# Fused window attention and two expert layers: a third group's queries and keys sent ahead, exponentials and weight splits moved between steps

## The chip, the cores and the metric

The kernel runs on one NeuronCore of one Trainium2 chip. The core has TensorE (PE, matrix products), VectorE (DVE), ScalarE (ACT), GpSimd (POOL) and SyncE (SP, which here issues all transfers). Each works through a queue of its own in order, and they meet only at semaphores. The metric is device time in microseconds (us); less is better. Before: a median of 633.1 us.

## The reference

Three stages in a row, cut here to what matters:

```python
# window attention: 2 batches, 8 heads, 576 positions, head size 64, window 64
scores = 0.125 * q @ k.T;  scores = where(0 <= i - j < 64, scores, -1e9)
attn = exp(scores - max); attn = attn / (attn.sum() + 1e-9);  x = attn @ v
x = x as (1152 tokens, 512)
# first layer, 512 -> 2048 -> 512
h = x @ w_in;  x = (maximum(h, 0) + log1p(exp(-abs(h)))) @ w_out
# four gated expert layers, 512 -> 1024 -> 512 each
p = domain_probs / (sum + 1e-9);  out = sum over e of p[:, e] * (maximum(x @ w1[e], 0) @ w2[e])
```

## The kernel before, in words

**Precision by splitting.** Every operand of a large product is split into a rounded high part and the low remainder, and a product is three passes: high by high, high by low, low by high. A weight is split twice: the high part is a copy (`wa_hi`, `wb_hi`, done by ACT or DVE), the low part a subtraction (`wa_lo`, `wb_lo`, done by DVE or POOL) that needs the high part. `wa` is w_in, in eight pieces f for each half of its columns, `wb` is w_out likewise. On POOL one piece is subtracted in two halves (`up_low_half`, `down_low_half`), and only the second half raises the semaphore.

**Attention** is worked in 24 units of 192 queries by two heads. A unit u passes six stations: scores on PE (line 969), mask and row maximum on DVE (`masked_scores`, line 660), three exponentials with row sums on ACT (`softmax_exp`, line 475), reciprocal of the row sums on DVE (`row_inverse`, lines 669 and 671) and the multiplication by it (`normalise_first` on DVE, line 676, or `normalise` on POOL, line 417), transposition on PE (line 982) and its copy on ACT (`copy_pT`, line 484), and the weighing of the values on PE (line 995). ACT then makes the high part of the result (`x_high`, line 491) and DVE the low one (`x_low`, line 684). Two units make a group: its queries, keys and values are one block of 1024 KB, and go as one transfer or as two (queries and keys 640 KB, values 384 KB). `SPLIT_GROUPS` is the number of groups whose scores wait for a semaphore of their own; the others' scores wait for the whole block.

**The prelude** runs units 0 to 9 through these stations, one after another (loop over j), while the first pieces of w_in are split. `FIRST_SPLIT` says after which j DVE rounds which piece.

**The steps.** Then 48 steps k follow, one for each piece f of w_in and chunk of 384 tokens. PE does in step k: the up product of piece k (line 1008, 12 matmuls; in steps 0 and 1 half of them is done already), the transposition of unit k+8 (ahead of the up product for k < 3, behind it later), the scores of unit k+10, from step 3 on the down product of step k-3 (line 1028, 12 matmuls), and the weighing of unit k+8. ACT and DVE compute the softplus of the up product on the way: `absolute`, `exponential`, `logarithm` on ACT (lines 499, 504, 511), `rounded`, `relu_ln`, `activation` on DVE (lines 692, 698, 706), and `lost` on POOL (line 424), on which `activation` waits; `hidden_high` (ACT, line 516) waits on `activation`. `LATE_SPLIT` says in which step ACT and DVE split which remaining piece of w_in.

The down product of step 0 is the first work of PE that reads `wb`: it waits for piece 0 of `wb_hi` and `wb_lo`. In the kernel before, ACT makes that high part just ahead of step 0 and POOL the low part ahead of its step loop.

Behind the 48 steps stand eight half experts of 14 products and nine token tiles each, which the change does not touch. All orders are written out by hand, by these loops and tables.

Of the kernel before, what the change touches and what calls it, by code (L numbers as in the profile page):

```python
# [21 lines left out]
FT = FB // P  # L22
# [9 lines left out]
N_WARM = 8  # L32
SLOTS = 3
EARLY = 2
SPLIT_GROUPS = 2
Q_COLS = 2 * 3 * P
K_COLS = 2 * (UNIT + WIN)
UNIT_QK = 3 * P + UNIT + WIN
# [4 lines left out]
STEPS = NB1 * NCH * FT  # L43
N_UNITS = NCH * UPC
SCORED = 10
# [9 lines left out]
def two_stage_mlp_after_window_attention(nc, units, w_in, w_out, probs, w1, w2, out):  # L55
    ctx = ExitStack()
    with ctx:
# [231 lines left out]

        FIRST_SPLIT = {3: 0, 4: 1, 5: 2, 6: 3, 9: 4}
        LATE_SPLIT = {1: 5, 3: 6, 4: 7}

        def f32(ap):
            return ap.bitcast(F32)
# [11 lines left out]
        def _(sp):  # L308
# [12 lines left out]
            def first_values(g):  # L321
                sp.dma_start(slots[g][:, QK:SLOT], units[g][:, QK:SLOT]).then_inc(unit_landed[g], 16)  # L322
# [23 lines left out]
            sp.dma_start(slots[0][:, UNIT_QK:2 * UNIT_QK], units[0][:, UNIT_QK:2 * UNIT_QK]).then_inc(scores_landed[0], 16)  # L346
            first_queries_keys(1)
            first_values(0)
            first_values(1)
            attention_inputs(2)  # L350
            up_weights(0, up_in(0), (0,))
            attention_inputs(3)
            up_weights(0, up_in(0), (1,))
# [36 lines left out]
        @block.gpsimd  # L390
        def _(pool):
            steps = [0]

            def step(ins):

                steps[0] += 1
                ins.then_inc(consts, 1)
                pool.wait_ge(consts, steps[0])

            step(pool.memset(mask[:, :, :], 0.0))  # L400
            step(pool.memset(ident[:, :], 0.0))

            for h in range(2):
                m = mask[WIN * h:WIN * h + WIN, :, :]
                step(pool.affine_select(out=m, in_=m, compare_op=ALU.is_gt, fill=NEG, base=0,
                                        pattern=[[0, 2], [1, P]], channel_multiplier=-1))
                step(pool.affine_select(out=m, in_=m, compare_op=ALU.is_ge, fill=NEG, base=WIN,
                                        pattern=[[0, 2], [-1, P]], channel_multiplier=1))
            step(pool.memset(mask[:, 0, 0:WIN], NEG))
            step(pool.affine_select(out=ident[:, :], in_=ident[:, :], compare_op=ALU.not_equal, fill=1.0, base=0,  # L410
                                    pattern=[[-1, P]], channel_multiplier=1))
            assert steps[0] == N_CONSTS

            def normalise(u):
                pool.wait_ge(rinv_done, u + 1)
                p = prob[:, u % 3, :, :]
                pool.tensor_tensor(p, p, rinv[:, u % 3, :].rearrange("p (w o) -> p w o", o=1).to_broadcast([P, 3, P]),
                                   ALU.mult).then_inc(norm_done, 1)

            def lost(n, f):  # L420

                s, i = f % 2, h_count(n, f)
                pool.wait_ge(rnd_done, i)
                pool.tensor_tensor(sp_c[:, s, :], sp_e[:, s, :], sp_c[:, s, :], ALU.subtract).then_inc(lost_done, 1)  # L424

            def up_low_half(f, half):
                ks = slice(2 * half, 2 * half + 2)
                low = pool.tensor_tensor(wa[1][:, f, ks, :], raw_a[:, f // 2 % 2, ks, P * (f % 2):P * (f % 2) + P],
                                         f32(wa[0][:, f, ks, :]), ALU.subtract)
                if half == 1:  # L430
                    low.then_inc(wa_lo, 1)

            def down_low_half(half):
                cols = slice(DM // 2 * half, DM // 2 * half + DM // 2)
                low = pool.tensor_tensor(wb[1][:, 0, cols], raw_b[:, 0, 0, cols], f32(wb[0][:, 0, cols]), ALU.subtract)
                if half == 1:
                    low.then_inc(wb_lo, 1)

            for i in range(len(FIRST_SPLIT) - 1):
                pool.wait_ge(wa_hi, i + 1)  # L440
                up_low_half(i // 2, i % 2)
            for i, unit in zip(range(len(FIRST_SPLIT) - 1, 2 * len(FIRST_SPLIT)), (7, 8, 8, 9, 9, 9)):
                pool.wait_ge(norm_done, unit + 1)
                if i == 8:
                    pool.wait_ge(wb_hi, 1)
                    down_low_half(0)
                    down_low_half(1)
                    pool.wait_ge(wa_hi, 5)
                up_low_half(i // 2, i % 2)
            for k in range(STEPS):  # L450
                lost(k // FT, k % FT)
                if 0 < k < N_UNITS - SCORED:
                    normalise(k + SCORED)

        @block.scalar
        def _(act):
# [108 lines left out]
            for j in range(SCORED):  # L565
                if j >= 3:
                    x_high(j - 3)
                if j >= 2:
                    copy_pT(j - 2)
                if j == SCORED - 1:  # L570
                    x_high(UPC - 1)
                softmax_exp(j)
            split_down(0, 0)
            for k in range(STEPS):
                n, f = k // FT, k % FT
                if k < LAG:
                    copy_pT(k + WEIGHED)
                absolute(n, f)
                if LAG <= k < N_UNITS - WEIGHED:
                    copy_pT(k + WEIGHED)  # L580
                exponential(n, f)
                if k > 0:
                    hidden_high((k - 1) // FT, (k - 1) % FT)
                logarithm(n, f)
                if k < LAG:
                    x_high(k + WEIGHED)
                if k < N_UNITS - SCORED:
                    softmax_exp(k + SCORED)
                if LAG <= k < N_UNITS - WEIGHED:
                    x_high(k + WEIGHED)  # L590
                if k in LATE_SPLIT:
                    act.wait_ge(wa_hi, LATE_SPLIT[k])
                    split_up(0, LATE_SPLIT[k])
                if 0 < k - LAG + 1 < FT:
                    split_down(0, k - LAG + 1)
                if n == NCH - 1:
                    split_up(1, f)
                if 0 <= k - (NCH - 1) * FT - LAG - 1 < FT:
                    split_down(1, k - (NCH - 1) * FT - LAG - 1)
                if k in B_STEPS:  # L600
                    b_high(B_STEPS[k])
                if n == NB1 * NCH - 1:
                    a_high(f // 4, f % 4)
# [36 lines left out]
        def _(dve):  # L640
# [214 lines left out]
            for k in range(STEPS):  # L855
# [3 lines left out]
                if k < LAG:  # L859
                    rounded(n, f)  # L860
                    if k > 0:
                        hidden_low((k - 1) // FT, (k - 1) % FT)
                    relu_ln(n, f)
                    x_low(k + WEIGHED)
                    row_inverse(k + SCORED)
                    if k == 0:
                        normalise_first(SCORED)
                else:
                    rounded(n, f)
                    hidden_low((k - 1) // FT, (k - 1) % FT)  # L870
# [3 lines left out]
                    if k + WEIGHED < N_UNITS:  # L874
                        x_low(k + WEIGHED)
                activation(n, f)
                if n >= 1 and f == LAG - 1:
                    for t in range(KT):
                        first_out(n - 1, t)
# [306 lines left out]
```

## Time and profile before

| | us |
|---|---|
| median of three runs (633.09 to 633.54) | 633.1 |
| the profiled execution | 633.1 |
| its span, first to last instruction | 631.3 |
| busy in it: PE | 622.5 |
| DVE | 388.4 |
| ACT | 276.3 |
| POOL | 87.1 |

All times of the trace are counted from the start of the span. The profiled execution took 633.1 us in all, 1.8 us more than its span. A share of busy time is an average over the whole; the waits of PE all lie in particular places, which the rows below show.

### The profile page before, as it was taken

What the parts mean: (1) busy time and instruction counts of PE and PEld (TensorE: products, weight loads), DVE (VectorE), ACT (ScalarE), POOL (GpSimd) and SP (SyncE); (2) the same over time, 40 slices, a digit from 0 to 9 for tenths busy, and PEclk for the clock granted to TensorE, in tenths of its full rate; (3) what the DMA queues carried; (4) which work ended last, traced back from release to release, by engine and by line L of the source; (5) the groups of instructions that cost most, each with busy time, mean ns of one, the idle gap of its engine ahead of it and who ended that gap; (6) DMA issues with size and microseconds to landing.
All of it is one profiled execution on the core that took longest, in us unless ns stands there. A gap on an engine that the chain in (4) does not pass through costs nothing.

```text
span 631.3 us, 10131 instructions
## 1 busy us (share of the span) xinstructions
PE 622.5 (99%) x3880; PEld 578.8 (92%) x3880; DVE 388.4 (62%) x868; ACT 276.3 (44%) x635; POOL 87.1 (14%) x85
## 2 busy tenths in 40 slices
PE   8989999999999999999999999999999999999997
PEld 7889999999999999998998988988988988988986
DVE  5887665577646588887267277276276376376342
ACT  5887765556545465552342342332332432432410
POOL 2553333323332332000000000000000000000000
PEclk9999999999999999999999999999999999999999
DMA  8905130023200011023103103003003004000012
GB/s 325 385 26 200 69 134 1 33 101 134 67 2 0 2 34 34 1 67 101 35 0 101 34 1 103 31 1 108 27 1 124 11 1 132 3 0 1 2 51 100
DMA packets 11584, 40.78 MB, mean 65 GB/s; under 512 B 2320, under 2 KB 2320, under 8 KB 10256
## 3 DMA queue, kind: packets, MB, share of 16 engines
q1 hardware_dynamic: 11536, 40.13, 18.0%
q8 instruction: 31, 0.51, 0.4%
q14 instruction: 17, 0.14, 0.1%
HBM read 37.77 MB, written 2.36 MB: 64 GB/s over the span
## 4 chain that ended last, share of the span: by engine, by line
PE 95%; DVE 2%; DMA 1%; ACT 1%; issue 0%; SPq 0%
PE banks L1072 31%; PE banks L1059 28%; PE banks L1008 16%; PE banks L1028 16%; PE banks L969 2%; DMA unit_in<-in_units 1%; PE banks L995 1%; PE banks L982 1%; DVE prob L676 1%; DVE prob L660 0%; ACT prob L475 0%; DVE xy_lo L684 0%; DVE wa_hi L834 0%; DVE rinv L671 0%; SPq L322 0%
## 5 line engine op out<-in xcount | busy, mean ns | idle before, releaser
L1072 PE MATMUL banks<-wb_hi,ehid_hi 128*128 128x512 f32 x288 | 112.1, 389 | 0.0
L1072 PE MATMUL banks<-wb_lo,ehid_hi 128*128 128x512 f32 x288 | 112.1, 389 | 0.0
L1072 PE MATMUL banks<-wb_hi,ehid_lo 128*128 128x512 f32 x288 | 112.0, 389 | 0.0
L424 POOL TENSOR_TENSOR sp_c<-sp_e,sp_c 128x384 f32<-128x384 f32 x48 | 64.1, 1336 | 135.4 <-DVE sp_c L692 135.4
L826 DVE SCALAR_TENSOR_TENSOR part<-banks,gate,part 128x512 f32<-128x512 f32 x63 | 47.3, 751 | 55.9 <-PE banks L1072 55.9
L1059 PE MATMUL banks<-T_lo,aop_hi 128*128 128x288 f32 x256 | 75.6, 295 | 0.0
L1059 PE MATMUL banks<-T_hi,aop_lo 128*128 128x288 f32 x256 | 75.6, 295 | 0.0
L1059 PE MATMUL banks<-T_hi,aop_hi 128*128 128x288 f32 x256 | 75.3, 294 | 0.0
L1008 PE MATMUL banks<-xy_hi,wa_hi 128*128 128x384 f32 x192 | 66.3, 345 | 0.0
L1028 PE MATMUL banks<-hid_hi,wb_hi 128*128 128x384 f32 x192 | 65.8, 343 | 0.1
L1072 PEld LDWEIGHTS banks<-wb_hi,ehid_lo 128*128 128x128 f32 x288 | 54.1, 188 | 11.3
L1028 PE MATMUL banks<-hid_hi,wb_lo 128*128 128x384 f32 x192 | 64.3, 335 | 0.0
L1028 PE MATMUL banks<-hid_lo,wb_hi 128*128 128x384 f32 x192 | 64.3, 335 | 0.0
L1008 PE MATMUL banks<-xy_hi,wa_lo 128*128 128x384 f32 x192 | 64.2, 335 | 0.0
L1008 PE MATMUL banks<-xy_lo,wa_hi 128*128 128x384 f32 x192 | 64.2, 334 | 0.0
L1072 PEld LDWEIGHTS banks<-wb_hi,ehid_hi 128*128 128x128 f32 x288 | 54.1, 188 | 11.0
L1072 PEld LDWEIGHTS banks<-wb_lo,ehid_hi 128*128 128x128 f32 x288 | 54.1, 188 | 10.9
L499 ACT ACTIVATE sp_e<-banks 128x384 f32<-128x384 f32 x48 | 23.5, 489 | 76.1 <-PE banks L1008 76.1
L1059 PE MATMUL banks<-B_hi,aop_lo 128*128 128x288 f32 x192 | 56.7, 295 | 0.0
L1059 PE MATMUL banks<-B_lo,aop_hi 128*128 128x288 f32 x192 | 56.6, 295 | 0.0
L1059 PE MATMUL banks<-B_hi,aop_hi 128*128 128x288 f32 x192 | 56.4, 294 | 0.0
L547 ACT ACTIVATE kept<-banks 128x576 f32<-128x576 f32 x16 | 10.4, 650 | 90.9 <-PE banks L1059 90.9
(98 smaller groups left out, 1235.3 us busy)
## 6 DMA issues: line engine op xcount, KB each, us to landing
unit_in<-in_units SPq DMA_DIRECT2D x8, 1024.0 KB, 7.5
raw_a<-in_w SPq DMA_DIRECT2D x16, 512.0 KB, 3.3
raw_b<-in_w SPq DMA_DIRECT2D x16, 512.0 KB, 3.3
raw_a<-in_w_in SPq DMA_DIRECT2D x8, 512.0 KB, 5.5
raw_b<-in_w_out SPq DMA_DIRECT2D x8, 512.0 KB, 4.1
out_dram<-part SPq DMA_DIRECT2D x9, 256.0 KB, 2.0
part<-in_units SPq DMA_DIRECT2D x2, 1024.0 KB, 12.8
unit_in<-in_units SPq DMA_DIRECT2D x2, 384.0 KB, 6.5
```

The source lines that it names most:

```text
L424: pool.tensor_tensor(sp_c[:, s, :], sp_e[:, s, :], sp_c[:, s, :], ALU.subtract).then_inc(lost_done, 1)
L499: act.activation(sp_e[:, s, :], up_bank(i - 1)[:, 0:CH], ACT.Abs).then_inc(abs_done, 1)
L547: act.activation(kept[i][:, :, :], Z[i], ACT.Copy).then_inc(p1_copied, 1)
L676: m = dve.tensor_scalar(prob[:, u % 3, w, :], prob[:, u % 3, w, :], rinv[:, u % 3, w:w + 1], None, ALU.mult)
L826: dve.scalar_tensor_tensor(out=acc[:, T, :], in0=TOKEN_BANKS[T], scalar=gate[:, T, e:e + 1], in1=acc[:, T, :], op0=ALU.mult, op1=ALU.add). ...
L969: m = pe.matmul(score_bank(u)[:, P * w:P * w + P], q_slots[s][:, u % 2, w, :], k_slots[s][:, u % 2, WIN * w:WIN * w + P], start=True, stop ...
L982: m = pe.transpose(pT_bank(u)[:, P * w:P * w + P], prob[:, u % 3, w, :], ident[:, :])
L995: m = pe.matmul(o_bank(u)[D * h:D * h + D, WIN * w:WIN * w + WIN], v_slots[s][:, w, c:c + D], probT[:, u % 2, w, WIN * h:WIN * h + WIN], s ...
L1008: m = pe.matmul(bank[:, 0:CH], wa[a][:, f, k, :], xy[x][:, c, k, :], start=(k == 0 and i == 0), stop=(k == KT - 1 and i == 2))
L1028: m = pe.matmul(sums[t][:, 0:CH], wb[a][:, f, P * t:P * t + P], hid[x][:, f, :], start=(f == 0 and i == 0), stop=(f == FT - 1 and i == 2))
L1059: m = pe.matmul(into[:, s, :], aop[a][:, i, row, k, :], bop[name][b][:, k, HC * s:HC * s + HC], start=(fresh and k == 0 and j == 0), stop= ...
L1072: m = pe.matmul(TOKEN_BANKS[T], ehid[x][:, i, P * T:P * T + P], wb[a][:, f, :], start=(i == 0 and j == 0), stop=(i == 3 and j == 2))
```

## The change

Four things are moved.

1. The queries and keys of group 2 (units 4 and 5) become a transfer of their own, ahead of the values of group 1; the values of group 2 follow those. `SPLIT_GROUPS` goes from 2 to 3, so the scores of units 4 and 5 wait for the queries and keys alone.
2. On ACT the exponentials of unit 9 go ahead of `x_high(7)`, and those of unit 10 ahead of the logarithm of step 0. The multiplication of unit 10 goes from DVE to POOL, behind `lost` of step 0; DVE's `row_inverse(10)` goes ahead of `relu_ln`.
3. Piece 4 of w_in: its high part goes from DVE's j = 9 to the end of DVE's step 0, its low part (two halves on POOL) from ahead of POOL's steps to the end of step 1. Pieces 5, 6 and 7 go from steps 1, 3 and 4 to steps 3, 4 and 5.
4. Piece 0 of w_out: its high part goes on ACT from ahead of step 0 to the end of step 1, its low part (two halves on POOL) from ahead of the steps to the end of step 2.

The diff:

```diff
--- before.py
+++ after.py
@@ -32,7 +32,7 @@
 N_WARM = 8
 SLOTS = 3
 EARLY = 2
-SPLIT_GROUPS = 2
+SPLIT_GROUPS = 3
 Q_COLS = 2 * 3 * P
 K_COLS = 2 * (UNIT + WIN)
 UNIT_QK = 3 * P + UNIT + WIN
@@ -289,8 +289,8 @@
 
 
 
-        FIRST_SPLIT = {3: 0, 4: 1, 5: 2, 6: 3, 9: 4}
-        LATE_SPLIT = {1: 5, 3: 6, 4: 7}
+        FIRST_SPLIT = {3: 0, 4: 1, 5: 2, 6: 3}
+        LATE_SPLIT = {3: 5, 4: 6, 5: 7}
 
         def f32(ap):
             return ap.bitcast(F32)
@@ -346,8 +346,9 @@
             sp.dma_start(slots[0][:, UNIT_QK:2 * UNIT_QK], units[0][:, UNIT_QK:2 * UNIT_QK]).then_inc(scores_landed[0], 16)
             first_queries_keys(1)
             first_values(0)
+            first_queries_keys(2)
             first_values(1)
-            attention_inputs(2)
+            first_values(2)
             up_weights(0, up_in(0), (0,))
             attention_inputs(3)
             up_weights(0, up_in(0), (1,))
@@ -436,21 +437,24 @@
                 if half == 1:
                     low.then_inc(wb_lo, 1)
 
-            for i in range(len(FIRST_SPLIT) - 1):
+            for i in range(len(FIRST_SPLIT)):
                 pool.wait_ge(wa_hi, i + 1)
                 up_low_half(i // 2, i % 2)
-            for i, unit in zip(range(len(FIRST_SPLIT) - 1, 2 * len(FIRST_SPLIT)), (7, 8, 8, 9, 9, 9)):
+            for i, unit in zip(range(len(FIRST_SPLIT), 2 * len(FIRST_SPLIT)), (7, 8, 8, 9)):
                 pool.wait_ge(norm_done, unit + 1)
-                if i == 8:
+                up_low_half(i // 2, i % 2)
+            for k in range(STEPS):
+                lost(k // FT, k % FT)
+                if k < N_UNITS - SCORED:
+                    normalise(k + SCORED)
+                if k == 1:
+                    pool.wait_ge(wa_hi, len(FIRST_SPLIT) + 1)
+                    up_low_half(len(FIRST_SPLIT), 0)
+                    up_low_half(len(FIRST_SPLIT), 1)
+                if k == 2:
                     pool.wait_ge(wb_hi, 1)
                     down_low_half(0)
                     down_low_half(1)
-                    pool.wait_ge(wa_hi, 5)
-                up_low_half(i // 2, i % 2)
-            for k in range(STEPS):
-                lost(k // FT, k % FT)
-                if 0 < k < N_UNITS - SCORED:
-                    normalise(k + SCORED)
 
         @block.scalar
         def _(act):
@@ -567,10 +571,9 @@
                     x_high(j - 3)
                 if j >= 2:
                     copy_pT(j - 2)
+                softmax_exp(j)
                 if j == SCORED - 1:
                     x_high(UPC - 1)
-                softmax_exp(j)
-            split_down(0, 0)
             for k in range(STEPS):
                 n, f = k // FT, k % FT
                 if k < LAG:
@@ -581,11 +584,15 @@
                 exponential(n, f)
                 if k > 0:
                     hidden_high((k - 1) // FT, (k - 1) % FT)
+                if k == 0:
+                    softmax_exp(SCORED)
                 logarithm(n, f)
                 if k < LAG:
                     x_high(k + WEIGHED)
-                if k < N_UNITS - SCORED:
+                if 0 < k < N_UNITS - SCORED:
                     softmax_exp(k + SCORED)
+                if k == 1:
+                    split_down(0, 0)
                 if LAG <= k < N_UNITS - WEIGHED:
                     x_high(k + WEIGHED)
                 if k in LATE_SPLIT:
@@ -860,11 +867,12 @@
                     rounded(n, f)
                     if k > 0:
                         hidden_low((k - 1) // FT, (k - 1) % FT)
+                    if k == 0:
+                        row_inverse(SCORED)
                     relu_ln(n, f)
                     x_low(k + WEIGHED)
-                    row_inverse(k + SCORED)
-                    if k == 0:
-                        normalise_first(SCORED)
+                    if k > 0:
+                        row_inverse(k + SCORED)
                 else:
                     rounded(n, f)
                     hidden_low((k - 1) // FT, (k - 1) % FT)
@@ -874,6 +882,8 @@
                     if k + WEIGHED < N_UNITS:
                         x_low(k + WEIGHED)
                 activation(n, f)
+                if k == 0:
+                    up_high(len(FIRST_SPLIT))
                 if n >= 1 and f == LAG - 1:
                     for t in range(KT):
                         first_out(n - 1, t)
```

POOL, from the last pieces of w_in that it splits ahead of the steps to its step 3. `sp_c` is written by `lost`, `prob` by the multiplication of a unit, `wa_lo` by a half of a w_in piece, `wb_lo` by a half of piece 0 of w_out. Before:

```order
L428 TENSOR_TENSOR wa_lo<-raw_a,wa_hi 128x256 [waits norm_done] x4
L435 TENSOR_TENSOR wb_lo<-raw_b,wb_hi 128x256 [waits wb_hi,norm_done]
L435 TENSOR_TENSOR wb_lo<-raw_b,wb_hi 128x256
L428 TENSOR_TENSOR wa_lo<-raw_a,wa_hi 128x256 [waits wa_hi]
L428 TENSOR_TENSOR wa_lo<-raw_a,wa_hi 128x256 [waits norm_done]
L424 TENSOR_TENSOR sp_c<-sp_e,sp_c 128x384 [waits rnd_done] x2
L417 TENSOR_TENSOR prob<-prob,rinv 128x384 [waits rinv_done]
L424 TENSOR_TENSOR sp_c<-sp_e,sp_c 128x384 [waits rnd_done]
L417 TENSOR_TENSOR prob<-prob,rinv 128x384 [waits rinv_done]
```

Now, on the same engine over the same stretch:

```order
L429 TENSOR_TENSOR wa_lo<-raw_a,wa_hi 128x256 [waits norm_done] x4
L425 TENSOR_TENSOR sp_c<-sp_e,sp_c 128x384 [waits rnd_done]
L418 TENSOR_TENSOR prob<-prob,rinv 128x384 [waits rinv_done]
L425 TENSOR_TENSOR sp_c<-sp_e,sp_c 128x384 [waits rnd_done]
L418 TENSOR_TENSOR prob<-prob,rinv 128x384 [waits rinv_done]
L429 TENSOR_TENSOR wa_lo<-raw_a,wa_hi 128x256 [waits wa_hi]
L429 TENSOR_TENSOR wa_lo<-raw_a,wa_hi 128x256
L425 TENSOR_TENSOR sp_c<-sp_e,sp_c 128x384 [waits rnd_done]
L418 TENSOR_TENSOR prob<-prob,rinv 128x384 [waits rinv_done]
L436 TENSOR_TENSOR wb_lo<-raw_b,wb_hi 128x256 [waits wb_hi]
L436 TENSOR_TENSOR wb_lo<-raw_b,wb_hi 128x256
```

The two halves of `wb_lo` stood ahead of all `sp_c` and now stand behind the third `sp_c` and the third `prob`, which is that of unit 12.

ACT, from the last unit of the prelude to the middle of step 1 (`prob,rowsum` are a unit's exponentials, `sp_e` and `sp_l` the softplus, `probT` the copied transposition). Before:

```order
L491 ACTIVATE xy_hi<-banks 128x192 [waits pv_done]
L475 ACTIVATE prob,rowsum<-prob,negmax 128x128 [waits negmax_done]
L475 ACTIVATE prob,rowsum<-prob,negmax 128x128 x2
L467 ACTIVATE wb_hi<-raw_b 128x512 [waits raw_b_in0]
L484 ACTIVATE probT<-banks 128x384 [waits pv_done,pT_done]
L499 ACTIVATE sp_e<-banks 128x384 [waits up_done]
L504 ACTIVATE sp_e<-sp_e 128x384 [waits abs_done]
L511 ACTIVATE sp_l<-sp_e 128x384 [waits e_done]
L491 ACTIVATE xy_hi<-banks 128x192 [waits pv_done]
L475 ACTIVATE prob,rowsum<-prob,negmax 128x128 [waits negmax_done]
L475 ACTIVATE prob,rowsum<-prob,negmax 128x128 x2
L484 ACTIVATE probT<-banks 128x384 [waits pv_done,pT_done]
```

Now:

```order
L479 ACTIVATE prob,rowsum<-prob,negmax 128x128 [waits negmax_done]
L479 ACTIVATE prob,rowsum<-prob,negmax 128x128 x2
L495 ACTIVATE xy_hi<-banks 128x192 [waits pv_done]
L488 ACTIVATE probT<-banks 128x384 [waits pv_done,pT_done]
L503 ACTIVATE sp_e<-banks 128x384 [waits up_done]
L508 ACTIVATE sp_e<-sp_e 128x384 [waits abs_done]
L479 ACTIVATE prob,rowsum<-prob,negmax 128x128 [waits negmax_done]
L479 ACTIVATE prob,rowsum<-prob,negmax 128x128 x2
L515 ACTIVATE sp_l<-sp_e 128x384 [waits e_done]
L495 ACTIVATE xy_hi<-banks 128x192 [waits pv_done]
L488 ACTIVATE probT<-banks 128x384 [waits pv_done,pT_done]
L503 ACTIVATE sp_e<-banks 128x384 [waits up_done]
```

The exponentials of unit 9 stand ahead of `x_high(7)`, those of unit 10 ahead of the logarithm, and the copy of `wb_hi` between the two is gone (it stands behind the exponentials of unit 11 now).

SP, its first transfers. Before:

```order
L345 DMA unit_in<-in_units 128x640
L346 DMA unit_in<-in_units 128x640
L319 DMA unit_in<-in_units 128x1280
L322 DMA unit_in<-in_units 128x768 x2
L314 DMA unit_in<-in_units 128x2048
L330 DMA raw_a<-in_w_in 128x1024
```

Now:

```order
L345 DMA unit_in<-in_units 128x640
L346 DMA unit_in<-in_units 128x640
L319 DMA unit_in<-in_units 128x1280
L322 DMA unit_in<-in_units 128x768
L319 DMA unit_in<-in_units 128x1280
L322 DMA unit_in<-in_units 128x768 x2
L330 DMA raw_a<-in_w_in 128x1024
```

The block of group 2 (2048 columns) has become 1280 and 768 columns, and the 1280 have passed the values of group 1. PE's order is the same in both kernels.

## Rows read from the trace of the kernel before

**Rows 1.** The page: busy time, share, instructions; granted TensorE clock in forty slices.

```profile
PE 622.5 (99%) x3880; PEld 578.8 (92%) x3880; DVE 388.4 (62%) x868; ACT 276.3 (44%) x635; POOL 87.1 (14%) x85
PEclk9999999999999999999999999999999999999999
```

**Rows 2.** Busy time by stretch: length, each engine's busy us, clock, DMA share, GB/s.

```profile
31.00:33.40 2.40, 1.22 (x18) 0.92 (x17) 2.02 (x6) 1.55 (x5) 2.16 (x3) 1.00 0.66 225
...
150.00:300.00 150.00, 149.96 (x869) 144.95 (x868) 106.88 (x206) 74.53 (x153) 33.09 (x24) 1.00 0.13 43
```

**Rows 3.** Issue of group 4's transfer (start, us), and its size and landing.

```profile
5.73 0.44 SPq L314 DMA_DIRECT2D part<-in_units  x1
...
part<-in_units SPq DMA_DIRECT2D x1, 1024.0 KB, 14.3
```

**Rows 4.** Timeline of PE, prelude: start, us, line, operation, count [idle before, releaser].

```profile
7.47 0.94 PE L969 MATMUL banks<-unit_in 128*128 128x128 f32 x6 [0.44 <-DMA unit_in<-in_units]
...
11.91 0.94 PE L969 MATMUL banks<-unit_in 128*128 128x128 f32 x6 [0.53 <-DMA unit_in<-in_units]
...
20.05 0.94 PE L969 MATMUL banks<-part 128*128 128x128 f32 x6
...
21.64 0.55 PE L982 MATMUL banks<-ident,prob 128*128 128x128 f32 x3 [0.15 <-DVE prob L676]
```

**Rows 5.** Timeline of PE, steps 0 to 3.

```profile
28.11 0.83 PE L969 MATMUL banks<-unit_in 128*128 128x128 f32 x6
...
33.49 0.55 PE L982 MATMUL banks<-ident,prob 128*128 128x128 f32 x3 [1.17 <-DVE prob L676]
...
37.24 0.57 PE L995 MATMUL banks<-probT,unit_in 128*64 128x64 f32 x12 [0.44 <-issue]
...
40.84 0.42 PE L1028 MATMUL banks<-hid_hi,wb_hi 128*128 128x384 f32 x1
```

**Rows 6.** Timeline of DVE, prelude and steps 0 to 2.

```profile
12.89 0.29 DVE L660 CUSTOM_DVE_ANT_0 prob<-banks,mask 128x128 f32<-128x128 f32 x1 [0.42 <-PE banks L969]
...
29.41 0.29 DVE L660 CUSTOM_DVE_ANT_0 prob<-banks,mask 128x128 f32<-128x128 f32 x1
...
31.79 1.65 DVE L676 TENSOR_SCALAR prob<-prob,rinv 128x128 f32<-128x128 f32 x3
...
40.38 0.24 DVE L669 TENSOR_SCALAR rowsum<-rowsum 128x3 f32<-128x3 f32 x1
```

**Rows 7.** Timeline of ACT, steps 0 to 3.

```profile
29.39 0.53 ACT L511 ACTIVATE sp_l<-sp_e 128x384 f32<-128x384 f32 x1
...
30.03 0.39 ACT L475 ACTIVATE prob<-prob,negmax 128x128 f32<-128x128 f32 x1
...
32.06 0.52 ACT L504 ACTIVATE sp_e<-sp_e 128x384 f32<-128x384 f32 x1
33.94 0.53 ACT L516 ACTIVATE hid_hi<-sp_l 128x384 fp32r<-128x384 f32 x1 [1.35 <-DVE sp_l L706]
34.37 0.51 ACT L511 ACTIVATE sp_l<-sp_e 128x384 f32<-128x384 f32 x1
...
40.20 0.46 ACT L499 ACTIVATE sp_e<-banks 128x384 f32<-128x384 f32 x1
```

**Rows 8.** Timeline of POOL, steps 0 to 2.

```profile
29.28 1.55 POOL L435 TENSOR_TENSOR wb_lo<-raw_b,wb_hi 128x256 fp32r<-128x256 f32 x2
30.79 1.41 POOL L428 TENSOR_TENSOR wa_lo<-raw_a,wa_hi 128x256 fp32r<-128x256 f32 x2
32.16 0.99 POOL L424 TENSOR_TENSOR sp_c<-sp_e,sp_c 128x384 f32<-128x384 f32 x1
34.89 1.26 POOL L424 TENSOR_TENSOR sp_c<-sp_e,sp_c 128x384 f32<-128x384 f32 x1 [1.73 <-DVE sp_c L692]
36.74 1.06 POOL L417 TENSOR_TENSOR prob<-prob,rinv 128x384 f32<-128x384 f32 x1 [0.59 <-DVE rinv L671]
...
40.91 1.07 POOL L417 TENSOR_TENSOR prob<-prob,rinv 128x384 f32<-128x384 f32 x1 [0.31 <-DVE rinv L671]
```

## The prediction

> **What bounds the kernel now.** The page comes first: PE is busy for 622.5 of 631.3 us, and the granted clock is 1.00 (the level of 2.4 GHz) in every slice [rows 1]. So only PE's idle time can be won, 8.8 us in all. The windows tell where it lies: from 150 to 300 us PE idles 0.04 us, while between 31.0 and 33.4 it works 1.22 of 2.40 [rows 2]. The down product of step 0 starts at 40.84 [rows 5], and behind it the steps run wall to wall. A gain or a loss ahead of it therefore reaches the end whole, and the question is when that down product starts in the changed kernel. The timelines up to there show four waits that the change touches: 0.53 us for group 2's block at 11.91, 0.15 for DVE at 21.64 [rows 4], 1.17 for the multiplied unit 10 at 33.49, and 0.44 at 37.24 for the copy of unit 10 [rows 5]. That copy stands on ACT's queue, and ACT had waited 1.35 us for `activation(0)` [rows 7], since `lost(0)` ran on POOL only at 32.16, behind two halves of w_out and two of w_in [rows 8].
>
> **Part 1, the transfer.** The queries and keys of group 1 end PE's wait at 7.47, and group 2's block ends it at 11.91 [rows 4]: 384, 384 and 1024 KB in 4.4 us. The new transfer is in after the first 384 and its own 640, 1024 of these 1792 KB, so at 7.5 + 2.5 = 10.0. PE, which had idled 0.53 us, then runs the scores of unit 4 at 11.4 or sooner. DVE binds next: it had idled 0.42 us before the mask of unit 4 [rows 6], and its chain moves forward by that 0.4, perhaps 0.5. The values of group 1 come later, 0.9 us behind the new transfer at 10.9, and those of group 2 at 11.9; units 2 and 4 are weighed only behind the scores of units 5 and 7, so nobody waits. But the transfers of groups 3 and 4 have the same bytes ahead of them as before. Group 4 is issued at 5.73 and lands 14.3 us later [rows 3], at 20.03, and PE's scores of unit 8 start at 20.05 [rows 4]: they can't move. From there to the transposition of unit 6 PE has only the weighing of unit 5 and the 0.15 us of idling. So of DVE's 0.4 PE gets 0.2 (bounds: 0, if the smaller packets delay group 4 by as much; 0.5, if its landing isn't what held the scores). One more issue of 0.44 us on SP costs nothing, as the transfers lag their issues by 14 us there.
>
> **Part 2, unit 10.** With PE 0.2 us earlier, the scores of unit 10 start at 27.91 [rows 5], and their masks, which ended at 29.41 + 0.29 = 29.70 [rows 6], end at 29.50. ACT is idle then, as neither the w_out split nor the logarithm stands ahead: the exponentials of unit 10 start at 29.54 instead of 30.03 [rows 7]. DVE was ready to multiply 1.76 us behind that start (31.79, [rows 6]), so its reciprocals are done at 31.3; `lost(0)` has long run on an empty POOL, and POOL's multiplication at 1.06 [rows 8] ends at 32.4, where DVE took 1.65 beside a busy POOL [rows 6] and ended at 33.44. PE transposes unit 10 at 32.4, 1.1 us earlier. ACT's queue goes on: from the start of the exponentials through copy and absolute to `exponential(1)` 2.03 (30.03 to 32.06), to which logarithm and `x_high` add 0.64 (29.39 to 30.03), and 0.43 to the next instruction of that size (33.94 to 34.37). That is 3.10: `hidden_high(0)` starts at 32.64 instead of 33.94, 1.30 us earlier, and `activation(0)` is ready for it. From there to `absolute(3)` ACT has the same queue as before, 6.26 us (33.94 to 40.20) [rows 7]: a split of w_in is replaced by one of w_out, of the same size. The copy and the weighing of unit 10 thus also come 1.3 earlier, and PE would reach the down product of step 0 at 40.84 - 1.30 = 39.5.
>
> **Part 3, the w_in pieces.** Piece 4 costs DVE one rounding in step 0 and POOL 1.41 in step 1 [rows 8]. The multiplication of unit 11 moves with ACT's chain and ends at 36.74 - 1.30 + 1.06 = 36.5 [rows 8], the halves at 37.9; the up product that needs them is that of step 4, behind the down product. Covered by 4 us. `lost(2)` stands behind the halves and takes up to 1.26 [rows 8]: done by 39.2. Pieces 5 to 7 are split two steps ahead of use: nothing. DVE no longer splits piece 5 in step 1, which wasn't on the path.
>
> **Part 4, piece 0 of w_out, decides.** Its low part is what the down product of step 0 waits for. Before, POOL had it at 29.28 + 1.55 = 30.83 [rows 8], ten us ahead of 40.84: the cover was complete. Now it stands behind the multiplication of unit 12, and that one started at 40.91 [rows 8], already later than the down product. Link by link: ACT's exponentials of unit 12 come 1.30 earlier, DVE's sums at 39.08 instead of 40.38 [rows 6], POOL's multiplication at 39.61 instead of 40.91 (`lost(2)` is done). It takes 1.07, the two halves took 1.55 [rows 8], and PE starts some 0.1 behind its releaser: 39.61 + 1.07 + 1.55 + 0.1 = 42.33. Lower bound: the halves at the 1.41 of two w_in halves and PE's gain of part 1 at 0.5, 41.9. Upper bound: `hidden_low` and `rounded` of DVE run beside the halves; `lost` took 0.99 and 1.26 in two places, 0.27 apart [rows 8], so two such delays, and one for DVE's own link, give 43.1. PE waits from 39.5 to 42.3, 2.8 us, and starts the down product 1.5 us later than before. Behind it all keeps its distance: the weighing of unit 11, its `x_high` and the splits of step 3 follow that product. What parts 1 and 2 won has gone into the wait.
>
> The sum: 42.33 - 40.84 = 1.5 on the profiled 633.1, which is also the median: **634.6 us**, 1.0024 of before. About 0.2% (1.3 us) is what a measurement of this kernel can tell from no change, so the forecast lies just above that.
>
> **A rule weighed.** DVE's three multiplications took 1.65 us for unit 10 while POOL worked beside them [rows 6]. The Trainium skill says in "SBUF — State Buffer", section "Who interferes with whom", that VectorE and GpSimd share a port pair as an exclusive lock, and the one that issues second is blocked until the first is done. By that rule the moved multiplication frees the two of each other in step 0, and step 2 puts three POOL instructions beside DVE's `rounded` and `hidden_low`; if each of these came first, the sum would go to its upper bound. The trace agrees on the stretching (1.26 against 0.99) and doesn't say who came first.
>
> **The rivals.**
>
> - *The cover holds.* If POOL ended the halves before 39.4, the down product would start at 39.5 and the whole gain reach the end: 633.1 - 1.3 = 631.8, faster. It is a gain at all once the halves end before 40.74. For that the multiplication of unit 12 would have to start at 38.1, 1.5 us ahead of my sum, and ACT's queue from 33.94 to 40.20 has nothing to give. For it speaks only that the waits of DVE and ACT in steps 1 and 2 could be read wrongly. 0.08.
> - *The wait eats the gain, and little more.* The same mechanism, with the start between 41.0 and 42.1: PE's gain of part 1 at 0.5, DVE's chain quicker by some tenths. 633.3 to 634.3, no measurable change. 0.34.
> - *Crowding on POOL.* The halves stretched by DVE up to the bound: 43.1, 635.4. Part of the slower side.
> - *The clock.* A wait of 2.8 us is longer than any of these rows; if the granted clock fell to its lower level (1.2 GHz) for as long, half of 2.8 would be lost, 1.4 more: 636.0. Against it: 1.00 even where PE worked 1.22 of 2.40 [rows 2]. 0.05. The Trainium skill, "TensorE: Matmul & The Clock Gate", section "Why this matters for your kernels", warns of idle gaps between bursts as the cause of such a fall; no row here shows one.
> - *The transfer does nothing.* If group 4 comes later by 0.2, part 1 vanishes and all moves by 0.2: 634.8, inside the forecast.
>
> **How the numbers follow.** Forecast with crowding (start between 42.1 and 43.1, 634.4 to 635.4) 0.52, no measurable change 0.34, gain 0.08, clock or something longer 0.06. Slower by over 0.2%: 0.58; within: 0.34; faster: 0.08. The range leaves out the gain, the clock and the edges: 632.9 to 635.7.
>
> **What would show it.** The scores of unit 4 at 11.4 or sooner, those of unit 8 still near 20.05 and the transposition of unit 6 near 21.4 confirm part 1. The transposition of unit 10 near 32.4 and `hidden_high(0)` near 32.6 with nearly no wait confirm part 2. A new wait of PE at the down product's first row, some 2.8 us, released by POOL's `wb_lo`, confirms part 4; without it the forecast is wrong. If that wait is there and the time still falls, PE had waits in the later steps that I took for none.

## The result and the profile after

| | us |
|---|---|
| kernel before, median of six runs (633.09 to 634.21) | 633.31 |
| changed kernel, median of six runs (636.39 to 637.76) | 636.64 |
| ratio, with its 95% interval | 1.0054 [1.0043, 1.0065] |
| profiled execution of the changed kernel | 636.44 |
| its span (before: 631.3) | 634.7 |

The changed kernel is 3.3 us slower. The forecast was 634.6 with a range up to 635.7, so the sign was right and the time lies outside the range.

The page answers to [rows 1]. PE's busy time is nearly the same, its instructions are the same, and one slice of the granted clock is no longer full:

```profile
PE 622.9 (98%) x3880; PEld 579.6 (91%) x3880; DVE 387.2 (61%) x865; ACT 276.5 (44%) x635; POOL 88.0 (14%) x86
PEclk9989999999999999999999999999999999999999
```

The timeline of PE, prelude and steps 0 to 3 (start, us, line, operation, count, idle before and releaser), answers to [rows 4, 5]. The first four rows are the scores of units 2, 4, 6 and 8; the row at 42.82 is the first matmul of the down product of step 0. Dots stand for rows left out.

```profile
7.58 0.94 PE L979 MATMUL banks<-unit_in 128*128 128x128 f32 x6 [1.25 <-DMA unit_in<-in_units]
...
10.77 0.83 PE L979 MATMUL banks<-unit_in 128*128 128x128 f32 x6
...
15.87 0.94 PE L979 MATMUL banks<-part 128*128 128x128 f32 x6 [1.34 <-DMA part<-in_units]
...
20.23 0.94 PE L979 MATMUL banks<-part 128*128 128x128 f32 x6 [0.78 <-DMA part<-in_units]
...
21.59 0.55 PE L992 MATMUL banks<-ident,prob 128*128 128x128 f32 x3
...
31.97 0.57 PE L1005 MATMUL banks<-probT,part 128*64 128x64 f32 x12 [0.46 <-issue]
32.47 0.55 PE L992 MATMUL banks<-ident,prob 128*128 128x128 f32 x3
...
36.01 0.57 PE L1005 MATMUL banks<-probT,unit_in 128*64 128x64 f32 x12 [0.23 <-issue]
...
39.02 0.83 PE L979 MATMUL banks<-unit_in 128*128 128x128 f32 x6
42.82 0.66 PE L1038 MATMUL banks<-hid_hi,wb_hi 128*128 128x384 f32 x1 [2.96 <-POOL wb_lo L436]
43.27 0.52 PE L1038 MATMUL banks<-hid_lo,wb_hi 128*128 128x384 f32 x1
...
46.51 0.57 PE L1005 MATMUL banks<-probT,unit_in 128*64 128x64 f32 x12
```

Up to 39.02 PE is 1.2 us ahead of before (36.01 against 37.24 [rows 5]); the 1.17 us of idling ahead of the transposition of unit 10 are gone. Then it waits 2.96 us for POOL's `wb_lo`, which no row of before had, and starts the down product at 42.82 instead of 40.84: 1.98 us late. The first matmuls of that product take 0.66 and 0.52 us, where in before the first took 0.42 [rows 5] and the others 0.33 to 0.35. So the twelve take 46.51 - 42.82 = 3.69 us. In before, where the product began at 40.84, the weighing behind it began at 43.13 (the row below), after 2.29. That is 1.40 more, and 1.98 + 1.40 = 3.38 is the whole difference of the spans (634.7 - 631.3 = 3.4).

The windows of PE say what the 1.40 is (stretch, length, busy us and count, granted clock, DMA share, GB/s). First the changed kernel:

```profile
42.00:42.50 0.50, 0.00 (x0) 1.00 0.00 0
42.50:43.00 0.50, 0.18 (x1) 0.55 0.00 0
43.00:46.00 3.00, 3.00 (x10) 0.51 0.00 0
46.00:46.50 0.50, 0.50 (x4) 1.00 0.12 33
```

The clock is granted at its full level while PE waits, falls to half (1.2 instead of 2.4 GHz) as the work resumes, and is back at 46.0. At half speed 3 us of work hold 1.5 us' worth. The same view of before shows 1.00 over its down product, and its timeline the weighing behind it:

```profile
40.50:43.00 2.50, 2.50 (x18) 1.00 0.01 3
```

```profile
43.13 0.39 PE L995 MATMUL banks<-probT,unit_in 128*64 128x64 f32 x5
```

The Trainium skill ("TensorE: Matmul & The Clock Gate", section "Why this matters for your kernels") warns of just such a fall behind an idle gap between bursts. The trace agrees here: the gap is 2.96 us and the price 1.40.

The end of the chain of work that leads to the start, in order of time (start, us, what):

```profile
39.44 0.19 DVE rinv L678
39.62 0.07 issue
39.69 1.07 POOL prob L418
40.76 1.81 POOL wb_lo L436 x2
42.57 0.25 issue
42.82 3.77 PE banks L1038 x12
```

Ahead of these links the chain runs through DVE: its `hidden_low` of step 1 starts at 37.42 and takes 1.09 us, beside the two halves of piece 4 of w_in that part 3 put on POOL at 36.55.

### The profile page after: what moved, and what is told of

It is laid out like the page before. It is cut to its first block, busy times and chain, and to the rows that moved or that the text cites. A ratio compares the mean times of both kernels' runs of the same rounds, so it can differ in the third digit from the quotient of the medians.

```text
span 634.7 us, 10129 instructions
## 1 busy us (share of the span) xinstructions
PE 622.9 (98%) x3880; PEld 579.6 (91%) x3880; DVE 387.2 (61%) x865; ACT 276.5 (44%) x635; POOL 88.0 (14%) x86
## 3 DMA queue, kind: packets, MB, share of 16 engines
HBM read 37.77 MB, written 2.36 MB: 63 GB/s over the span
## 4 chain that ended last, share of the span: by engine, by line
PE 94%; DMA 2%; ACT 1%; SPq 1%; DVE 1%; POOL 0%; issue 0%; ACTq 0%
PE banks L1082 31%; PE banks L1069 28%; PE banks L1038 16%; PE banks L1018 15%; DMA part<-in_units 2%; PE banks L979 1%; PE banks L1005 1%; PE banks L992 1%; ACT prob L479 0%; POOL wb_lo L436 0%; SPq L322 0%; POOL prob L418 0%; ACT sp_e L508 0%; DVE hid_lo L718 0%; SPq L330 0%
```

## The experiments

Every time below is a median with the kernel before run on the same chip. "PE starts" is the start of the down product of step 0.

**Part 4 undone.** The low part of piece 0 of w_out goes back ahead of the steps.

```diff
+            pool.wait_ge(wb_hi, 1)
+            down_low_half(0)
+            down_low_half(1)
             for k in range(STEPS):
...
-                if k == 2:
-                    pool.wait_ge(wb_hi, 1)
-                    down_low_half(0)
-                    down_low_half(1)
...
+            split_down(0, 0)
             for k in range(STEPS):
...
-                if k == 1:
-                    split_down(0, 0)
```

> The changed kernel with part 4 alone undone: piece 0 of w_out is split as in the kernel before (high part on ACT ahead of step 0, low part on POOL ahead of lost(0)); parts 1 to 3 stay. Theory A (the wait for the low part of w_out, and the clock fall right behind it, are the whole loss): PE reaches the down product of step 0 at about 39.6 with no wait, against 42.82 in the changed kernel and 40.84 before; granted clock 1.00 throughout; 633.3 - 1.25 = 632.1 us. Rival B (the clock falls for some other reason, such as idling in the prelude): a stretch at the lower level shows here too and the time is about 633.5.

Measured 632.48 us (631.56 to 633.0) against 633.52: 0.9982 [0.9973, 0.9991]. PE starts without a wait:

```profile
40.11 0.42 PE L1036 MATMUL banks<-hid_hi,wb_hi 128*128 128x384 f32 x1
```

So part 4 alone costs some 4 us beside parts 1 to 3, and the rest of the change is a gain of 1.0. The rows of POOL say why the two halves fit ahead of the steps:

```profile
29.34 1.42 POOL L436 TENSOR_TENSOR wb_lo<-raw_b,wb_hi 128x256 fp32r<-128x256 f32 x2
31.06 1.01 POOL L425 TENSOR_TENSOR sp_c<-sp_e,sp_c 128x384 f32<-128x384 f32 x1 [0.30 <-DVE sp_c L697]
```

POOL idles 0.30 us behind them, waiting for DVE: piece 4 of w_in had made the room already, and part 4 freed nothing that was needed.

**The converse: part 4 alone, in the kernel before.**

```diff
-                    pool.wait_ge(wb_hi, 1)
-                    down_low_half(0)
-                    down_low_half(1)
...
+                if k == 2:
+                    pool.wait_ge(wb_hi, 1)
+                    down_low_half(0)
+                    down_low_half(1)
...
-            split_down(0, 0)
...
+                if k == 1:
+                    split_down(0, 0)
```

> The kernel before with part 4 alone: the split of piece 0 of w_out moved on ACT to the end of step 1 and on POOL to the end of step 2; nothing else. Theory A: POOL is freed ahead of lost(0), so hidden_high(0) comes about 0.9 us earlier; ACT has one split more in step 1 (0.5). POOL's halves end at about 43.2, PE waits some 3.4 us, starts at 43.4, and the clock falls behind it (1.4): 633.3 + 2.6 + 1.4 = 637.3 us. Rival B (the loss comes from the exponentials or the transfer): not slower than 634.

Measured 637.27 (636.76 to 638.34) against 633.52: 1.0064 [1.0051, 1.0076]. The wait for `wb_lo` is 2.87 us here, and yet the twelve matmuls behind it run at full speed in the profiled execution. The clock fell elsewhere, at 9 us, behind a wait for the first transfers:

```profile
8.64 1.43 PE L971 MATMUL banks<-unit_in 128*128 128x128 f32 x6 [2.05 <-DMA unit_in<-in_units]
44.80 0.41 PE L1030 MATMUL banks<-hid_hi,wb_hi 128*128 128x384 f32 x1 [2.87 <-POOL wb_lo L435]
```

```profile
9.00:12.00 3.00, 3.00 (x17) 0.50 1.01 422
45.00:48.00 3.00, 3.00 (x26) 1.00 0.03 5
```

The start at 44.80 also holds transfers that landed 1.17 us later than before's (8.64 against 7.47 [rows 4]). So part 4 is enough for the loss, but this run doesn't price its pieces. That the median is the expected 637.3 is partly luck: the wait was expected at 3.4 us with the fall of the clock behind it, and the profile shows 2.87 and the fall elsewhere.

**The wait filled.** The clock is told apart from the wait by giving PE work in it: sixteen matmuls of 384 columns ahead of the down product, into the bank that it overwrites. They are work beyond the reference's, and change nothing of the output.

```diff
+                if s == LAG:
+                    pe.wait_ge(x_lo, ALT_UNITS - 1)
+                    for _ in range(16):
+                        pe.matmul(ps[2][:, 0:CH], wa[0][:, 3, 0, :], xy[0][:, 0, 0, :], start=True, stop=True)
                 if s >= LAG:
```

> The changed kernel with 16 matmuls of 384 columns added on PE just ahead of the down product of step 0, into a bank that this product overwrites; they fill some 2.8 us of the wait of 2.96. The start of the down product stays near 42.8. Theory A (the wait of PE lets the clock fall): the clock stays at 1.00, the 12 matmuls of the down product take 2.3 us instead of 3.7, time 636.6 - 1.4 = 635.2 us. Rival B (the clock falls for another reason): 636.6 us, with the same stretch at the lower level.

Measured 635.37 (634.67 to 636.44) against 633.52: 1.0032 [1.0021, 1.0042], 1.3 us less than the changed kernel, with more work in it:

```profile
39.84 3.05 PE L1139 MATMUL banks<-xy_hi,wa_hi 128*128 128x384 f32 x16
43.09 0.41 PE L1038 MATMUL banks<-hid_hi,wb_hi 128*128 128x384 f32 x1 [0.20 <-POOL wb_lo L436]
...
45.34 0.57 PE L1005 MATMUL banks<-probT,unit_in 128*64 128x64 f32 x12
```

PE starts at 43.09, 0.27 later than in the changed kernel, and is through the twelve at 45.34, in 2.25 us instead of 3.69. `wb_lo` is as late as before; it is the idling that cost the clock.

The same was run with eight matmuls, which leave half of the wait, and the changed kernel was run once more beside it on the same chip:

> The changed kernel with 8 instead of 16 added matmuls ahead of the down product of step 0: they fill 1.4 us of the wait, 1.6 remain. Theory A: the start stays near 42.8; if a wait of 1.5 us leaves the clock alone, as in the variant with the halves ahead of unit 12, the time is 635.3 us and few executions show a mean clock of 0.997 or less. If any wait there lets it fall: 636.6, and all do.

> The changed kernel itself once more, beside the one with 8 added matmuls, for the share of executions in which the clock falls. Theory A: nearly all executions show a mean clock of 0.997 or less, and 636.6 us. If the falls seen so far were luck: about one in five, as in the kernel before, and 635.2 for the others.

With eight 635.89 (634.72 to 637.1), 1.0040 [1.0027, 1.0052]; the changed kernel 636.54 (635.35 to 636.66), 1.0047 [1.0033, 1.0061], both against 633.17. The start of the down product in the timeline of PE, of the kernel with eight and then of the changed one:

```profile
43.24 0.41 PE L1038 MATMUL banks<-hid_hi,wb_hi 128*128 128x384 f32 x1 [1.52 <-POOL wb_lo L436]
43.49 0.33 PE L1038 MATMUL banks<-hid_lo,wb_hi 128*128 128x384 f32 x1
```

```profile
42.44 0.62 PE L1038 MATMUL banks<-hid_hi,wb_hi 128*128 128x384 f32 x1 [2.95 <-POOL wb_lo L436]
```

Behind a wait of 1.52 us the matmuls take 0.41 and 0.33, behind one of 2.95 the first takes 0.62 again, and the twelve take 3.82 (the weighing behind them starts at 46.26), so the price is 1.53 there. Over the executions, each of which records a mean clock: the changed kernel lay at 0.997 or below in 10 of 11, and its eleventh (0.999) was its quickest by 0.8 us; with eight matmuls 1 of 5 (the slowest, 637.1), with sixteen 2 of 7, the kernel before 8 of the 68 beside the experiments (none of the 11 beside the last two kernels). The intervals of the two medians overlap, so it is the rows and this count that carry the point, more than the ratios. A mean doesn't say where in an execution the clock fell: part 4 alone lay at 0.997 in 5 of 5, and its profile has that fall at 9 us; the transfer alone (below) lay there in 4 of 12, without the long wait.

**The halves one place earlier on POOL**, behind `lost(2)` and ahead of the multiplication of unit 12:

```diff
                 lost(k // FT, k % FT)
+                if k == 2:
+                    pool.wait_ge(wb_hi, 1)
+                    down_low_half(0)
+                    down_low_half(1)
                 if k < N_UNITS - SCORED:
```

> The changed kernel with the two halves of piece 0 of w_out ahead of the multiplication of unit 12 on POOL instead of behind it, both still behind lost(2). Theory A: lost(2) ends at 39.4, the halves at 41.0, PE's wait is 1.5 us and ends at 41.2. If the clock stays at 1.00 after a wait of that length, the time is 633.3 + 0.35 = 633.7; if it falls as it did behind 2.96 us, 635.1. Rival B (the position behind the multiplication of unit 12 is not what the wait is made of): start near 42.8 and 636.6 as in the changed kernel.

Measured 633.82 (633.23 to 635.21) against 633.52: 1.0007 [0.9998, 1.0016]. POOL and PE:

```profile
38.73 1.32 POOL L425 TENSOR_TENSOR sp_c<-sp_e,sp_c 128x384 f32<-128x384 f32 x1
40.01 1.73 POOL L436 TENSOR_TENSOR wb_lo<-raw_b,wb_hi 128x256 fp32r<-128x256 f32 x2
```

```profile
41.99 0.41 PE L1038 MATMUL banks<-hid_hi,wb_hi 128*128 128x384 f32 x1 [1.47 <-POOL wb_lo L436]
```

PE starts 0.83 earlier than in the changed kernel and the clock holds (the product's 1.40): 2.2 of the 2.3 us between the spans (634.7 and 632.4). The medians lie 2.8 apart. The profile of this kernel started late, its transfers having landed 0.8 us later (scores of unit 2 at 8.37 against 7.58), which accounts for the smaller distance of the spans. One place on POOL turns the loss into no change.

**Parts 1 to 3 apart.** First the transfer alone, in the kernel before:

```diff
-SPLIT_GROUPS = 2
+SPLIT_GROUPS = 3
...
             first_values(0)
+            first_queries_keys(2)
             first_values(1)
-            attention_inputs(2)
+            first_values(2)
```

> The kernel before with part 1 alone (the queries and keys of group 2 ahead of the values of group 1). Theory A (DVE gains about a us in the prelude, but groups 3 and 4 land when they did, so PE gains 0.1 to 0.2 at most, and its wait for unit 10 stays): 633.4 us against 633.5 before, no measurable change; scores of unit 4 earlier by 0.5 to 1, scores of unit 8 still 12.6 us behind those of unit 2. Rival C (the first half of the gain of the good variant comes from the transfer): 633.0 or less.

Then parts 2 and 3 without it (the first experiment, with these lines undone):

> The variant with part 4 undone, and part 1 undone too: parts 2 and 3 alone. Theory A: nearly all of that variant's gain stays, 632.6 us against its 632.5. Rival C: 633.0 or more.

The transfer alone: 633.44 (632.74 to 635.15) against 633.59, 1.0002 [0.9994, 1.0011]. Without it: 632.17 (631.8 to 633.13), 0.9980 [0.9971, 0.9988], with PE's start at 39.86:

```profile
39.86 0.42 PE L1035 MATMUL banks<-hid_hi,wb_hi 128*128 128x384 f32 x1
```

That is the 632.48 of all three parts, or a little better. Where the transfer's gain goes is seen in its own profile. The first row is the scores of unit 2, the second those of unit 4, the third those of unit 6:

```profile
8.23 0.94 PE L970 MATMUL banks<-unit_in 128*128 128x128 f32 x6 [0.90 <-DMA unit_in<-in_units]
...
11.37 0.83 PE L970 MATMUL banks<-unit_in 128*128 128x128 f32 x6
...
16.50 0.94 PE L970 MATMUL banks<-part 128*128 128x128 f32 x6 [1.43 <-DMA part<-in_units]
```

The scores of unit 4 follow those of unit 2 by 3.14 us instead of 4.44 [rows 4], and PE then waits 1.43 us for group 3: 16.50 - 8.23 = 8.27. In the kernel before, whose scores of unit 6 are the row below, it is 15.69 - 7.47 = 8.22.

```profile
15.69 0.94 PE L969 MATMUL banks<-part 128*128 128x128 f32 x6 [0.19 <-DMA part<-in_units]
```

Now parts 1 and 2 without part 3 (pieces 4 to 7 of w_in as before, and on POOL the old order ahead of the steps):

> The kernel before with parts 1 and 2 alone; the splits of w_in and w_out stay where they were. Theory A: POOL still has two halves of w_out and two of w_in ahead of lost(0), which starts at about 31.5 instead of 32.16; unit 10 is multiplied behind it and transposed at 33.4, hidden_high(0) starts at 33.1, and PE's down product of step 0 comes 0.6 us earlier than before: 632.9 us. If the moved splits (part 3) gave nothing (rival D), this would be as good as the variant with part 4 undone, 632.5.

Measured 633.42 (633.18 to 634.37) against 633.59, 1.0002 [0.9994, 1.0011]; I had expected a gain. POOL and PE:

```profile
32.12 1.00 POOL L425 TENSOR_TENSOR sp_c<-sp_e,sp_c 128x384 f32<-128x384 f32 x1
33.08 0.82 POOL L418 TENSOR_TENSOR prob<-prob,rinv 128x384 f32<-128x384 f32 x1
```

```profile
33.96 0.55 PE L986 MATMUL banks<-ident,prob 128*128 128x128 f32 x3 [1.14 <-POOL prob L418]
```

PE's wait of 1.17 [rows 5] is there as before, with POOL in DVE's place: `lost(0)` stands behind four halves, and the multiplication behind `lost(0)`. The early exponentials bring nothing until part 3 has emptied POOL. Part 3 without part 2 was not run, so what it would bring by itself stays open.

**A better place for the transfer.** The wait for group 3 suggests sending groups 3 and 4 each ahead of the block of w_in that stood ahead of it (pieces 0 and 1, pieces 2 and 3), with the roundings of those pieces one or two units later. On top of the first experiment:

```diff
-        FIRST_SPLIT = {3: 0, 4: 1, 5: 2, 6: 3}
+        FIRST_SPLIT = {4: 0, 5: 1, 7: 2, 8: 3}
...
-            up_weights(0, up_in(0), (0,))
             attention_inputs(3)
-            up_weights(0, up_in(0), (1,))
+            up_weights(0, up_in(0), (0,))
             attention_inputs(4)
+            up_weights(0, up_in(0), (1,))
```

> The variant with part 4 undone, and in addition the transfers of groups 3 and 4 each sent ahead of the w_in block that stood ahead of it; DVE rounds pieces 0 to 3 of w_in at j = 4, 5, 7 and 8 instead of 3, 4, 5 and 6. Theory A (what capped part 1 is the landing of groups 3 and 4): the scores of unit 6 no longer wait for their transfer, DVE's chain runs without a gap, PE gains another 0.5 us by the transposition of unit 6: 632.0 us. If the landing wasn't the cap: 632.5 as without it.

Measured 632.45 (631.83 to 633.89) against 633.59, 0.9985 [0.9976, 0.9994]: no better than without it. The wait for group 3 is gone and another has come:

```profile
15.59 0.94 PE L977 MATMUL banks<-part 128*128 128x128 f32 x6
...
26.81 0.41 PE L1016 MATMUL banks<-xy_hi,wa_hi 128*128 128x384 f32 x1 [1.45 <-POOL wa_lo L429]
```

Three of POOL's first four halves wait for one or two roundings more than they need (`wa_hi` at i + 1 where piece i // 2 is enough). With the wait made exact:

```diff
-                pool.wait_ge(wa_hi, i + 1)
+                pool.wait_ge(wa_hi, i // 2 + 1)
...
                 pool.wait_ge(norm_done, unit + 1)
+                pool.wait_ge(wa_hi, i // 2 + 1)
```

> As the variant with groups 3 and 4 sent ahead of their w_in blocks, but POOL waits for each half's own piece of w_in instead of two pieces further. That variant's gain by the transposition of unit 6 (0.9 us) was lost to a wait of 1.45 us for POOL's low half of piece 1, which stood behind a wait for piece 3. Theory A: this wait goes, PE keeps 0.5 us or more: 631.5 to 631.8 us. If the early gain is taken by something else again: 632.2.

Measured 631.67 (631.16 to 631.79) against 633.17: **0.9972 [0.9961, 0.9983]**, the lowest ratio here, 1.5 us below the one before. Its interval overlaps those of the first experiment and of parts 2 and 3 alone (0.9982 and 0.9980), so that it beats these is not shown. The wait for POOL at 26.8 is gone:

```profile
26.82 0.35 PE L1017 MATMUL banks<-xy_hi,wa_hi 128*128 128x384 f32 x1
...
38.69 0.42 PE L1037 MATMUL banks<-hid_hi,wb_hi 128*128 128x384 f32 x1
```

## Why the prediction was right and wrong

**Right.** The bound was read rightly: all that changes ahead of the down product of step 0 reaches the end whole (3.38 there, 3.4 in the span). Part 2: the transposition of unit 10 at 32.47 (forecast 32.4), and `hidden_high(0)` without a wait at 32.71 (32.64). The first of these is in part luck, as its releaser was another than the one named. POOL's multiplication took 0.83 and not 1.06 and was over at 32.19 (first row below). PE stood at the weighing of unit 9 in front, which started at 31.97 behind an idle time of 0.46: the copy of unit 9 (ACT, 31.40 to 31.87) now stands behind the exponentials of unit 10. Part 4: PE would have reached the down product at 39.02 + 0.59 = 39.61 (39.5), where 0.59 is what the scores take until the down product starts behind them when nothing waits (39.27 to 39.86 in the kernel of parts 2 and 3). POOL's multiplication of unit 12 starts at 39.69 (39.61):

```profile
31.36 0.83 POOL L418 TENSOR_TENSOR prob<-prob,rinv 128x384 f32<-128x384 f32 x1 [0.43 <-DVE rinv L678]
...
39.69 1.07 POOL L418 TENSOR_TENSOR prob<-prob,rinv 128x384 f32<-128x384 f32 x1 [0.32 <-DVE rinv L678]
40.73 1.84 POOL L436 TENSOR_TENSOR wb_lo<-raw_b,wb_hi 128x256 fp32r<-128x256 f32 x2
```

**Mis-sized: the start, by 0.5.** The sum gave 42.33 and 42.82 came, inside the bounds of 41.9 and 43.1. The multiplication was 0.08 late. The two halves took 1.84 instead of 1.55: DVE's `hidden_low` ran beside them,

```profile
40.90 1.08 DVE L718 TENSOR_TENSOR hid_lo<-sp_l,hid_hi 128x384 fp32r<-128x384 f32 x1
```

and took 1.08. In before it took 0.55, and there it had started ahead of POOL's `lost` (39.34 [rows 8]), which then took 1.26 instead of 0.99:

```profile
39.18 0.55 DVE L711 TENSOR_TENSOR hid_lo<-sp_l,hid_hi 128x384 fp32r<-128x384 f32 x1
```

So in both places the one that started second was stretched. The Trainium skill says as much ("SBUF — State Buffer", section "Who interferes with whom"): the one that issues first holds the shared port pair, and the other is blocked. The trace agrees: POOL's first half started at 40.73 and `hidden_low` at 40.90. The rule stood in the prediction, and the sum took the duration from a place without that neighbour. And PE started 0.25 behind POOL's end (42.57), not 0.1; the same distance is 0.25 to 0.27 in the other five kernels and executions that wait there.

**Failed: the clock, put at nothing in the sum and at 0.05 among the rivals.** That rival gave 1.4 us for the fall of the clock and 1.40 is what the trace shows. Forecast 634.6 + 0.5 + 1.4 = 636.5, which is the profiled 636.44. The mechanism and its price stood in the prediction; the chance was wrong. The evidence against it was a stretch of before with PE at 1.22 of 2.40 us and a clock of 1.00 [rows 2]. That stretch is broken by matmuls, its longest wait is 1.17, and it says nothing on a wait of 2.8 in one piece. What the runs show in its place is 0.51 for 3 us behind a wait of 2.96, and 3.69 us for twelve matmuls instead of 2.29. Nothing in the trace of before excluded the fall, so its chance had to be well above what the range may leave out, and the range had to reach 636.0 and its own 0.5 beyond.

**Part 1: the limit was named at the wrong group.** I said that group 4's landing holds the scores of unit 8 (it does: 12.65 us behind those of unit 2, before 12.58), and missed that group 3's already holds those of unit 6. The row of before, 0.19 us of waiting at 15.69, says so. The end was the same, a transposition of unit 6 that gains 0.05 in absolute time (21.59 against 21.64) and 0.16 against the scores of unit 2. In the medians part 1 is worth nothing (633.44 against 633.59 alone, 632.48 against 632.17 with the rest).

**Not foreseen:** that part 2 wins nothing without part 3. The prediction said that `lost(0)` runs "on an empty POOL" and did not say that part 3 is what empties it.

## What to carry to other kernels

Work that is moved to free an engine must be followed to its reader: ask what now stands ahead of it on its new queue, and whether that chain is later than the reader. Price a new unbroken wait on TensorE as its length plus, as a case of its own, the work behind it at half speed (here 1.4 and 1.5 us behind 3 us); shorter, broken idling elsewhere is no evidence against that. And an exchange of engines (exponentials early, the multiplication to POOL) is worth what the receiving engine's queue allows, so the emptying belongs to the same edit (1.0002 without it here, 0.9980 with it and without the transfer).

## What the runs showed of the hardware

- The clock's fall comes with the resumed work: 1.00 in the window of the wait, 0.51 for 3 us behind it, and then 1.00 again. The length of the wait alone doesn't decide it: 2.96 and 2.95 us had it; 2.87 (part 4 alone), 2.54 (scores of unit 2 at 8.60 with groups 3 and 4 sent first) and 2.36 (at 8.44 with part 4 undone) didn't, while 2.05 (at 8.64, part 4 alone) had it. What else decides stays open.
- In the profiled executions the first transfers land at different times: the scores of unit 2 start between 7.36 and 8.64, and what follows shifts with them. The scores of unit 6 follow those of unit 2 by 8.2 to 8.3 us in each of them whose order of transfers around group 3 is that of before or of the change. Those of unit 8 vary more, from 12.0 to 13.3 us behind unit 2. So starts are to be compared from such points on, and times by medians of many runs.
- VectorE and GpSimd side by side: `hid_lo` took 0.55 where it started ahead of POOL's instruction and 1.08 where it started behind it. The two halves of POOL took 1.84 with `hid_lo` beside them, and 1.42 in the kernel with part 4 undone, where DVE's masks and `rounded` ran beside them and `rounded` took 0.74 instead of 0.35.
